# Moving the leaky ReLU from ScalarE to VectorE, and dropping the warm-up products, in a fused attention and two-MLP kernel

## The edit

Prelu on ScalarE goes: the block that comes straight from PSUM is now copied by ScalarE, and all four tiles of a unit are then treated on VectorE in place with max(0.01 h, h). The weight splits on ScalarE stand in another order beside it. The sums of weight blocks during attention are spread as one per pair, over pairs 2 to 9. The twelve products of zeros, and the memset that they need, are gone. SyncE no longer waits between the first loads. The scales of tanh and exp come from two registers, loaded once, instead of from a column in SBUF.

```diff
-        BLOCK_SUMS = {2: [(0, P5)], 3: [(0, P7)], 5: [(0, P6)], 6: [(0, P3), (1, P5)], 7: [(1, P7)], 9: [(1, P6)], 10: [(1, P3)]}
...
             sp.dma_start(qk_raw[0][:, 0:FIRST], qk[0][:, 0:FIRST]).then_inc(first_in, 16)
             load_qk(0)
-            sp.wait_ge(first_in, 16)
             load_qk(1)
...
-                               ACT.Tanh, scale=capc[:, 4:5]).then_inc(tanh_done, 1)
+                               ACT.Tanh, scale=scale_reg).then_inc(tanh_done, 1)
...
-                act.activation(c, c, ACT.Exp, scale=capc[:, 2:3], bias=capc[:, 6:7]).then_inc(exp_done, 1)
+                act.activation(c, c, ACT.Exp, scale=cap_reg, bias=capc[:, 6:7]).then_inc(exp_done, 1)
...
-            def hidden_11(s):
+            def keep_11(s):
                 act.wait_ge(prod_done, count[widx(s, P2)])
-                act.activation(g_tile(4 * s), ps[:, base(s) + BANK_A, 0:S], ACT.Prelu, alpha=0.01).then_inc(c11_kept, 1)
-
-
-            def leaky(s, b, taken):
-                act.wait_ge(taken, s + 1)
-                act.activation(g_tile(4 * s + b), g_tile(4 * s + b), ACT.Prelu, alpha=0.01).then_inc(g_done, 1)
+                act.activation(g_tile(4 * s), ps[:, base(s) + BANK_A, 0:S], ACT.Copy).then_inc(c11_kept, 1)
...
             act.wait_ge(cap_done, 1)
+            cap_reg, scale_reg = act.alloc_register("cap_reg"), act.alloc_register("scale_reg")
+            act.reg_load(cap_reg, capc[0:1, 2:3].bitcast(mybir.dt.int32))
+            act.reg_load(scale_reg, capc[0:1, 4:5].bitcast(mybir.dt.int32))
...
             for s in range(2, U1):
                 keep_p1(s)
-                leaky(s - 1, 2, c21_done)
                 for j in range(5):
                     weight_hi(widx(s, j) + 7)
                 if s == U1 - 1:
                     g_hi(0)
                     g_hi(1)
-                hidden_11(s)
-                weight_hi(widx(s, 5) + 7)
-                leaky_22_12(s)
-                weight_hi(widx(s, 6) + 7)
-            leaky(U1 - 1, 2, c21_done)
+                keep_11(s)
+                if s < U1 - 1:
+                    weight_hi(widx(s + 1, 5))
+                    weight_hi(widx(s + 1, 6))
+
+            weight_hi(W_OUT + 5)
+            weight_hi(W_OUT + 6)
...
             def hidden_22(s):
                 dve.wait_ge(a2_done, s + 1)
                 dve.tensor_tensor(g_tile(4 * s + 3), bank(s, BANK_B), a_t[s % 2][:, :], ALU.add).then_inc(c22_done, 1)
+                dve.wait_ge(c22_done, s + 1)
+                leaky(4 * s + 3, g_tile(4 * s + 3))
...
+            def leaky(k, h):
+                dve.scalar_tensor_tensor(h, h, 0.01, h, ALU.mult, ALU.max).then_inc(g_done, 1)
...
-            dve.memset(extra[:, 0:128], 0.0).then_inc(zeros_set, 1)
...
-                for s, j in BLOCK_SUMS.get(p, ()):
-                    s_part(s, j)
+                if 2 <= p < 10:
+                    s_part((p - 2) // 4, (P5, P7, P6, P3)[(p - 2) % 4])
                 keep_x(p)
...
-            pe.wait_ge(zeros_set, 1)
-            for _ in range(12):
-                pe.matmul(ps[:, PV, 0:128], extra[:, 0:128], extra[:, 0:128], start=True, stop=True)
-
             for i in ORDER:
                 scores(0, i)
```

More of the change, by code:

```diff
@@ L172, in build @@
         ones_set = sem("ones_set")
-        zeros_set = sem("zeros_set")
         cap_done = sem("cap_done")
@@ L619, in keep_p1 @@
                 act.activation(p1[s % 2][:, :], ps[:, base(s) + BANK_A, 0:S], ACT.Copy).then_inc(p1_kept, 1)
-            def hidden_11(s):
+            def keep_11(s):
                 act.wait_ge(prod_done, count[widx(s, P2)])
-                act.activation(g_tile(4 * s), ps[:, base(s) + BANK_A, 0:S], ACT.Prelu, alpha=0.01).then_inc(c11_kept, 1)
-            def leaky(s, b, taken):
-                act.wait_ge(taken, s + 1)
-                act.activation(g_tile(4 * s + b), g_tile(4 * s + b), ACT.Prelu, alpha=0.01).then_inc(g_done, 1)
-            def leaky_22_12(s):
-                leaky(s, 3, c22_done)
-                leaky(s, 1, c12_done)
+                act.activation(g_tile(4 * s), ps[:, base(s) + BANK_A, 0:S], ACT.Copy).then_inc(c11_kept, 1)
             def g_hi(i):
@@ L637, in g_hi @@
                 if i < N1:
-                    act.wait_ge(g_done, 3 * (f // 2 + 1))
-                    act.wait_ge(c11_kept, f // 2 + 1)
+                    act.wait_ge(g_done, 4 * (f // 2 + 1))
                 if i > 3:
@@ L695, in _ @@
             keep_p1(1)
-            hidden_11(0)
+            keep_11(0)
             weight_hi(widx(1, 5))
             weight_hi(widx(1, 6))
-            leaky_22_12(0)
             for j in range(5):
                 weight_hi(widx(2, j))
-            leaky(0, 2, c21_done)
-            hidden_11(1)
+            keep_11(1)
             weight_hi(widx(2, 5))
-            leaky_22_12(1)
             weight_hi(widx(2, 6))
@@ L955, in hidden_12, with hidden_11 @@
                 dve.tensor_tensor(g_tile(4 * s + 1), bank(s, BANK_C), u2[s % 2][:, :], ALU.add).then_inc(c12_done, 1)
+                dve.wait_ge(c12_done, s + 1)
+                leaky(4 * s + 1, g_tile(4 * s + 1))
+            def hidden_11(s):
+                dve.wait_ge(c11_kept, s + 1)
+                leaky(4 * s, g_tile(4 * s))
             def hidden_21(s):
@@ L959, in hidden_21 @@
                 dve.tensor_tensor(g_tile(4 * s + 2), bank(s, BANK_D), u2[s % 2][:, :], ALU.add).then_inc(c21_done, 1)
+                dve.wait_ge(c21_done, s + 1)
+                leaky(4 * s + 2, g_tile(4 * s + 2))
+            def leaky(k, h):
+                dve.scalar_tensor_tensor(h, h, 0.01, h, ALU.mult, ALU.max).then_inc(g_done, 1)
             def split_first():
@@ L1016, in _ @@
             hidden_12(1)
+            hidden_11(0)
             hidden_21(0)
+            hidden_11(1)
             hidden_21(1)
@@ L1044, in _ @@
                     g_lo(1)
+                hidden_11(s)
                 hidden_21(s)
```

## The computation

```python
# q, k, v: (2, 12, 448, 64); cap = 30
scores = scale * np.matmul(q, k.transpose(0, 1, 3, 2))
scores = cap * np.tanh(scores / cap)
attn = np.exp(scores - np.max(scores, axis=-1, keepdims=True))
attn = attn / (np.sum(attn, axis=-1, keepdims=True) + 1e-09)
x = np.matmul(attn, v)                      # then laid out as (896, 768)
h = x @ w_in                                # w_in (768, 2048)
x = np.maximum(0.01 * h, h) @ w_out         # first MLP
xn = x / np.sqrt(np.mean(x * x, -1) + 1e-06) * rms_g
g, val = xn @ w_gate, xn @ w_val            # (768, 1536) each
out = (g * (1.0 / (1.0 + np.exp(-g))) * val) @ w_out2
```

## Baseline

| | |
|---|---|
| time, median of 3 runs | 576.58 us (576.18 to 578.2) |
| profiled execution: its time, its span | 576.18 us, 574.4 us |
| TensorE products (PE), busy | 569.4 us, 99% |
| VectorE (DVE), busy | 357.6 us, 62% |
| ScalarE (ACT), busy | 277.2 us, 48% |
| GpSimd (POOL), busy | 271.6 us, 47% |
| chain that ended last | PE 92%, DVE 2%, POOL 2%, DMA 1%, issue 1%, ACT 1% |

### Profiler output for the unedited kernel

How to read it: one execution, slowest core, us unless ns; L and a number is a source line. 1 busy time by engine, 2 the same in 40 slices (tenths; PEclk the granted TensorE clock), 3 DMA queues, 4 the chain that set the end, 5 groups by cost and what they waited for, 6 DMA issues and landing times.

```text
span 574.4 us, 7775 instructions
## 1 busy us (share of the span) xinstructions
PE 569.4 (99%) x2829; PEld 496.7 (86%) x2829; DVE 357.6 (62%) x484; ACT 277.2 (48%) x452; POOL 271.6 (47%) x236
## 2 busy tenths in 40 slices
PE   8999999999999999999999999999999999999997
PEld 6556555789999999999999989999999999999997
DVE  4379897595555454326974698988788878511120
ACT  6888888226544455437533565333445435311110
POOL 1026373479565543236653487755688855000000
DMA  6355432113111231110210011611111124000001
GB/s 169 95 172 163 110 107 65 37 54 110 56 55 56 96 98 56 55 56 27 83 55 29 1 56 56 212 63 56 56 56 55 56 60 161 29 27 29 29 27 56
DMA packets 30006, 41.49 MB, mean 72 GB/s; under 512 B 17040, under 2 KB 18960, under 8 KB 29968
## 3 DMA queue, kind: packets, MB, share of 16 engines
q1 hardware_dynamic: 29824, 40.99, 22.7%
q10 hardware_dynamic: 144, 0.00, 0.0%
HBM read 38.15 MB, written 2.80 MB: 71 GB/s over the span
## 4 chain that ended last, share of the span: by engine, by line
PE 92%; DVE 2%; POOL 2%; DMA 1%; issue 1%; ACT 1%; DVEq 0%; POOLq 0%; ACTq 0%
PE ps L1332 40%; PE ps L1386 20%; PE ps L1463 15%; PE ps L1283 9%; PE ps L1264 3%; PE ps L1287 2%; PE ps L1268 2%; POOL sq_acc L520 1%; PE ps L1341 1%; DMA recip_row<-recips 1%; DVE x_lo L1084 0%; ACT probs L590 0%; DMA recips<-recip 0%; POOL x_lo L511 0%; DMA sums<-x_raw 0%
## 5 line engine op out<-in xcount | busy, mean ns | idle before, releaser
L500 POOL TENSOR_TENSOR w_lo<-w_raw,w_hi 128x384 fp32r<-128x384 f32 x92 | 107.7, 1174 | 134.6 <-ACT w_hi L613 134.2
L1332 PE MATMUL ps<-x_hi,w_hi 128*128 128x448 f32 x420 | 154.2, 367 | 0.4 <-POOL x_lo L511 0.2
L1332 PE MATMUL ps<-x_hi,w_lo 128*128 128x448 f32 x420 | 153.4, 365 | 0.0
L1332 PE MATMUL ps<-x_lo,w_hi 128*128 128x448 f32 x420 | 153.4, 365 | 0.0
L500 POOL TENSOR_TENSOR w_lo<-s_sum,w_hi 128x384 fp32r<-128x384 f32 x80 | 88.2, 1110 | 45.4 <-ACT w_hi L613 45.2
L1332 PEld LDWEIGHTS ps<-x_hi,w_hi 128*128 128x128 f32 x420 | 78.9, 188 | 8.8 <-issue 1.2
L1332 PEld LDWEIGHTS ps<-x_hi,w_lo 128*128 128x128 f32 x420 | 78.9, 188 | 6.3
L1332 PEld LDWEIGHTS ps<-x_lo,w_hi 128*128 128x128 f32 x420 | 78.9, 188 | 6.1
L613 ACT ACTIVATE w_hi<-s_sum 128x384 fp32r<-128x384 f32 x80 | 41.6, 524 | 79.7 <-PE ps L1332 71.4
L1283 PE MATMUL ps<-probs,v_ones 128*128 128x448 f32 x144 | 56.3, 540 | 0.4 <-ACT probs L596 0.4
L613 ACT ACTIVATE w_hi<-w_raw 128x384 fp32r<-128x384 f32 x92 | 47.3, 515 | 7.5 <-PE ps L1332 7.0
(11 more groups left out here) (143 smaller groups left out, 918.9 us busy)
## 6 DMA issues: line engine op xcount, KB each, us to landing
w_raw<-in_w_out SPq DMA_DIRECT2D x24, 384.0 KB, 3.1
w_raw<-in_w_in SPq DMA_DIRECT2D x16, 384.0 KB, 3.9
qk_raw<-in_qk SPq DMA_DIRECT2D x11, 480.0 KB, 4.3
w_raw<-in_w_gate SPq DMA_DIRECT2D x12, 384.0 KB, 3.1
w_raw<-in_w_val SPq DMA_DIRECT2D x12, 384.0 KB, 3.7
v_ones<-in_v SPq DMA_DIRECT2D x12, 224.0 KB, 3.3
recip_row<-recips SPq DMA_DIRECT2D x12, 224.0 KB, 3.2
v_raw<-in_w_out SPq DMA_DIRECT2D x4, 384.0 KB, 6.0
```

Of the source, the lines that this page charges most:

```text
L500: pool.tensor_tensor(w_lo[:, c], source, w_hi[:, c].bitcast(F32), ALU.subtract).then_inc(w_lo_done, 1)
L1332: last = pe.matmul(ps[:, base(s) + BANK_OF[j], 0:S], w[:, w_c], x[:, xs(j, c)], start=(j in (P1, P5, P7, P6) and c == 0 and w is w_hi and ...
```

## A guess before measuring

It took TensorE to bound the kernel; 576.6 us plus 0.8 us for the start and 0.5 us for the moved sums gave 577.9 us. It forecast 577.7 us, range 575.6 to 580.2.

## On the chip

Slower: a run takes 0.75% more time than it did.

The changed kernel takes 581.87 us in the median of 5 runs (580.46 to 582.25), the kernel before 577.43 us (576.18 to 578.2) in the same comparison. The ratio is 1.0075 with a 95% interval of 1.0055 to 1.0095: by the ratio 4.3 us are lost. The profiled execution of the changed kernel took 580.69 us, its span is 578.8 us, against 574.4 us.

The account below looks back on a forecast made before the run.

Parts of the forecast that it names:

- TensorE bounds this kernel: Whole kernel: TensorE busy 94.62 of 95.00 us from 105 to 200 us; other engines matter only where TensorE waits.
- nothing for the activation: First MLP: four added VectorE passes per unit, about 0.65 us each, fit its 2.95 us idle; counted as nothing.
- The other order of the weight splits: First MLP: earlier weight splits on ScalarE, counted as nothing.
- the moved sums at 0.5 us: Attention, two full pairs: a sum of 0.55 to 1.50 us delays the accumulator copy, losing 0 to 0.7 us twice; +0.5 us.
- a slack of 0.8 us: Attention: copy ended at 52.54 us, next weighing began near 53.3 us, so 0.8 us of delay costs nothing.
- the start at 0.8 us: Kernel start: scores 1.5 us earlier, slow passes +2.4 us, register loads 0.3 us, slower first loads 0.2 us; about +0.8 us.
- The slow passes: Kernel start: 12 passes of pair 0 take about 0.4 us instead of 0.2 us at TensorE's lower level; +2.4 us.
- The register loads: Kernel start: two register loads before the first tanh, priced by no row, put at 0.3 us.

## Review

### Why the prediction was wrong

**The main cause.** The change gives VectorE more work in the two places where TensorE already ran close behind it (attention, and the head of the first MLP), and delays the start on top. In the profiled executions the 4.4 us are 1.80 us in attention, 1.78 us before the first weighing and 1.01 us at the head of the first MLP. Alone, each with the scales in registers, the moved weight sums cost 1.92 us (ratio 1.0035, 1.0017 to 1.0054), the activation on VectorE 1.03 us (1.0020, 0.9999 to 1.0042) and the changed start 0.87 us (1.0019, 0.9998 to 1.0039); the registers alone gave a ratio of 1.0007 (0.9992 to 1.0022), no difference. The three add to 3.8 us of the 4.3 us measured; the sums are the largest part, and the only one that is clear of noise alone. Each of the three holds the registers: counted once, at their own median of 0.5 us, they leave 2.8 us, so the parts may also cost more together than alone.

**The prediction said that TensorE bounds the kernel and that only waits of TensorE matter: right.** Nothing behind 214 us lost time, and each loss is a wait or a slow pass of TensorE.

**It counted nothing for the activation: this step failed.** It said that VectorE has room for the four new passes of a unit (seven block products that give four tiles of hidden values). It took the steady state, where VectorE idled 2.95 us per unit before the last sum, and priced a pass at about 0.65 us. The passes measured 1.00 us in the mean and up to 1.45 us; the only two of the 32 without GpSimd work beside them took 0.62 us. VectorE's busy time between 105 and 200 us rose from 56.20 to 81.18 us. The steady state carried even that: from the third unit on, 342 passes of TensorE took 69.55 us without a further wait. The other order of the weight splits, also counted as nothing, cost nothing: no wait of TensorE of 0.2 us or more names them. The head of the MLP did not: there VectorE comes out of attention with a backlog, and the passes of units 0 and 1 stand in front of the first result sum of unit 2, the third. TensorE waited 1.1 us for it in the changed kernel, 1.9 us when the zero products were put back and 2.04 us when the activation was the only thing changed beside the registers; in none of the profiles with the activation on ScalarE did it wait there. The head should have been read apart from the later units.

**It put the moved sums at 0.5 us: right mechanism, term too small.** It said that a weight sum in pairs 4 and 8, where VectorE has the most to do, delays VectorE's copy out of PSUM and so TensorE's next weighing (the product of the probabilities with the values) by what exceeds a slack of 0.8 us. The slack was about right for the one profile that was read (the copy ended at 52.54 us, the weighing began at 53.56 us), but a price between 0.55 and 1.50 us was averaged. The sum took 1.50 us in both pairs, beside a subtraction of GpSimd each time; the long value was the one to use. In the changed kernel TensorE waited 0.87 us at pair 5, the weighing behind a wait took 4.75 us instead of 4.51 us, and 0.41 us at pair 9, where the copy and the exp ended together; with the sums alone changed the waits were 0.60 and 0.59 us. The Trainium skill ("SBUF — State Buffer", "SBUF: two separate sides") says that an operation of VectorE with two inputs in SBUF and one of GpSimd that reads SBUF exclude each other for a whole instruction. The traces agree: a weight sum of 1.50 us ended 0.41 us after the GpSimd operation that had begun 0.14 us before it, and such sums took 0.55 us without one. The slack was also less firm than one profile shows: with only the registers changed one small transfer came late, VectorE idled 2.35 us instead of 0.48 us, and TensorE waited 0.74 us with the sums in their old places.

**It put the start at 0.8 us: right side, too small by half; it took 1.78 us.** It let the scores start 1.5 us earlier, from data that would come only 0.2 us later. The data came 0.97 us later and the scores started 0.52 us earlier; with only the wait between the loads put back, the first cast moved from 5.46 us to 4.30 us and the first weighing from 13.59 us to 12.80 us. The slow passes were foreseen (twelve of them; 0.37 us apart instead of 0.20 us), and their number was about right: thirteen of the eighteen steps ahead of the first weighing, to 12.3 us, in the changed kernel. That it differs between executions was not foreseen: with only the start changed it was eight, to about 10.2 us, and the first weighing came at 12.84 us. The register loads were priced at 0.3 us; the first tanh began 0.95 us after the last constant was ready, also where its scores had been done for 0.9 us (with the zero products put back). In return tanh and exp became 0.09 us shorter each (means of 904 and 1695 ns before, 813 and 1605 ns after), which the prediction did not see.

**Undoing one part does not show its price.** With the zero products put back alone, TensorE reached the first weighing 1.4 us earlier and the kernel took 582.3 us, no less than the 581.9 us of the changed one: the gained time turned into longer waits for VectorE (1.6 instead of 1.3 us in attention, 1.9 instead of 1.1 us in the third unit), and the granted clock fell to 0.50 behind the last. The four single repairs had ratios of 1.0064 (wait between the loads), 1.0068 (activation), 1.0071 (sums) and 1.0078 (zero products) against 1.0075 for the whole change, with intervals that overlap: none of them alone shows a part's price.

**What stays open.** Whether the parts add: each part alone is known to about 1.2 us either way. The split between the two halves of the start was not timed without the other changes. Prelu itself was not run again on ScalarE; Relu took its place.

### What to carry to other kernels

Read the slack of an engine at the heads of the stages and in the fullest iterations, and not from its mean share or from the steady state; and price an added operation at the duration that it has beside the neighbour that will run there. When a chain of two engines takes turns at being the limit, time each part alone as well as taken away alone: a repair on one engine can be swallowed whole by waits for the other.

### What the runs showed of the hardware that had not been expected

Identical products follow each other in one of two rhythms, 202.7 ns or 206.7 ns, fixed after a gap of TensorE and kept to the next one: 459 passes took 93.61 us in the kernel before and in the run with only the start changed, 95.37 us in the runs with the activation put back and with only the registers changed, and 94.99 us with only the weight sums changed, where the slower rhythm set in at a gap at 131 us. What chooses the rhythm is open. That is 1.8 us, as much as the largest part of this change, and can hide or feign it in a single profile.

The granted clock fell to 0.50 for about 3 us in some executions: in one at 145.4 us, 1.2 us after a wait of 1.9 us had ended, and in two others near 345 us, right behind the short products of the sum of squares, where TensorE had stood still for no more than 0.3 us at a time (27 products took 7.20 and 7.12 us there instead of 5.57 us). Behind a wait of 2.04 us in another it stayed at 1.00, and so it did behind the same short products in the other kernels.

Dropping a wait between two loads cost the first of them about 1 us, though it had been issued ahead of the others: its data were first used at 4.29 to 4.49 us in the five kernels with the wait and at 5.32 to 5.46 us in the five without it.

The release of TensorE's clock at the start can be read from where the trace's clock records begin (12.53 us in the changed kernel, 12.22 us with the wait put back, 10.23 to 10.65 us in three others without zero products). The spacing of the passes changed at each of these times.
